# A routed mixture of experts on one core: tiles of 128 rows with the rows stationary, in place of tiles of 256 rows with the weights stationary

### Which function is being tuned?

```python
def _moe2_ref(x, expert_emb, tau, w1, w2):          # N, D, E, F = 3072, 384, 8, 1024
    N, D = x.shape
    E = w1.shape[0]
    xn = x / (np.linalg.norm(x, axis=-1, keepdims=True) + 1e-06)
    en = expert_emb / (np.linalg.norm(expert_emb, axis=-1, keepdims=True) + 1e-06)
    logits = xn @ en.T / tau
    expert_idx = np.argmax(logits, axis=1)
    ...
    gate_w = probs[np.arange(N), expert_idx]
    out = np.zeros((N, D), dtype=np.float32)
    for e in range(E):
        mask = expert_idx == e
        if not mask.any():
            continue
        h = np.maximum(x[mask] @ w1[e], 0.0)
        out[mask] = gate_w[mask, None] * (h @ w2[e])
    return out
```

### What does the change do?

A tile has 128 slots. In the first product the rows of `x` are the stationary operand and 512 weight columns move (four pieces of 128 hidden features at once, in two halves), so the result stands with the rows on the partitions. ScalarE takes the relu into `hrow`, TensorE turns it in four blocks of 128x128 for each half, ScalarE copies the high part out of the turned result and VectorE takes the low rest. The second product is as before, for one group of 128 rows. GpSimd gathers for the tile after the next one, the table's slots have four buffers, and the split of the next expert's weights is placed at other points of the first tile. ScalarE issues the loads of the weights behind all of that tile's work. In the diff the bodies of the old `up` and `down` are left out.

```diff
-    SLOTS = 256
-    SS = SLOTS // P
-    NPR = NF // 2
-    W1, W2 = slice(0, DM), slice(DM, WCOLS)
+    SLOTS = P
+    AHEAD = 4
+    FH = NF // 2
...
+    xg, yo = sb(keep, "xg", [P, DM]), sb(keep, "yo", [P, DM])
+    gh, gl = sb(keep, "gh", [P, KM, P], F32R), sb(keep, "gl", [P, KM, P], F32R)
+    hrow = sb(keep, "hrow", [P, 2, TOK])
...
-    ps_y, ps_t = bank[2:4], bank[6:8]
+    ps_hT, ps_y, ps_x = bank[2:4], bank[4][:, 0:DM], bank[6][:, 0:DM]
...
+            wait_apart(pool, passed["pool"], idxg_ok, g + 1)
+            nc.gpsimd.indirect_dma_start(
+                out=xg[:, :], out_offset=None, in_=xs[:, :],
+                in_offset=bass.IndirectOffsetOnAxis(ap=idx_g[:, 0:1], axis=0)).then_inc(gathered, 16)
...
+        def gather_next(g):
             pool.wait_ge(t_mm, g)
-            wait_apart(pool, passed["pool"], gathered, 16 * SS * g)
-            nc.gpsimd.tensor_copy(idx_g[:, :], tab[:, bass.ds(g % 2, 1), :, 0:1].squeeze(3).squeeze(1)).then_inc(
-                idxg_ok, 1)
-            wait_apart(pool, passed["pool"], idxg_ok, g + 1)
-            for j in range(SS):
-                nc.gpsimd.indirect_dma_start(
-                    out=xg[:, j, :], out_offset=None, in_=xs[:, :],
-                    in_offset=bass.IndirectOffsetOnAxis(ap=idx_g[:, j:j + 1], axis=0)).then_inc(gathered, 16)
+            wait_apart(pool, passed["pool"], gathered, 16 * g)
+            gather(g)
...
         gather(0)
+        gather_next(1)
         with pool.Fori(0, first_tile(pool, E2)) as g:
-            gather(g + 1)
-            pool.wait_ge(yo_ok, g + 1)
-            wait_apart(pool, passed["pool"], out_ok, 16 * SS * g)
-            nc.gpsimd.tensor_copy(idx_s[:, :], tab[:, bass.ds(g % 2, 1), :, 0:1].squeeze(3).squeeze(1)).then_inc(
-                tab_free, 1)
-            wait_apart(pool, passed["pool"], tab_free, g + 3)
-            for j in range(SS):
-                nc.gpsimd.indirect_dma_start(
-                    out=out[:, :], out_offset=bass.IndirectOffsetOnAxis(ap=idx_s[:, j:j + 1], axis=0),
-                    in_=yo[:, j, :], in_offset=None, bounds_check=N - 1,
-                    oob_is_err=False).then_inc(out_ok, 16)
+            gather_next(g + 2)
...
+        def row_half(g, half):
+            act.wait_ge(c_s1, 2 * g + half + 1)
+            nc.scalar.activation(hrow[:, half, :], ps_h[half][:, :], ACT.Relu).then_inc(c_row, 1)
+
+        def high_half(g, half):
+            act.wait_ge(c_th, 2 * g + half + 1)
+            nc.scalar.activation(hh[:, half, :], ps_hT[half][:, :], ACT.Copy).then_inc(c_hi, 1)
+
+        def weight_high(e, par, f):
+            act.wait_ge(rawT_in[f], 16 * (e + 2))
+            nc.scalar.activation(wh[1 - par][:, f, :], rawT[:, f, :], ACT.Copy).then_inc(wh2_ok, 1)
+
+        def load_raw(e, f):
+            act.wait_ge(w2_ok, NF * e + f + 1)
+            act.dma_start(rawT[:, f, :], w_top[bass.ds(e + 2, 1), f].squeeze(0)).then_inc(rawT_in[f], 16)
...
         def tile(g, e, par, more, load):
...
+            if more:
+                for f in range(2):
+                    weight_high(e, par, f)
+            row_half(g, 0)
+            high_half(g, 0)
+            row_half(g, 1)
+            split_x(g + 1)
+            if more:
+                weight_high(e, par, 2)
+            high_half(g, 1)
+            if more:
+                for f in range(3, NF):
+                    weight_high(e, par, f)
             if load:
-                load_raw(e, NF - 2)
+                for f in range(NF):
+                    load_raw(e, f)
...
+        def low_half(g, half):
+            dve.wait_ge(c_hi, 2 * g + half + 1)
+            nc.vector.tensor_tensor(hl[:, half, :], ps_hT[half][:, :], f32(hh[:, half, :]),
+                                    ALU.subtract).then_inc(c_lo, 1)
+
+        def weight_low(e, par, f):
+            dve.wait_ge(wh2_ok, NF * e + f + 1)
+            nc.vector.tensor_tensor(wl[1 - par][:, f, :], rawT[:, f, :], f32(wh[1 - par][:, f, :]),
+                                    ALU.subtract).then_inc(w2_ok, 1)
+
+        def gated(g):
+            dve.wait_ge(c_y, g + 2)
+            dve.wait_ge(out_ok, 16 * g)
+            nc.vector.tensor_scalar(yo[:, :], ps_y, tab[:, bass.ds(g % AHEAD, 1), 1:2].squeeze(1), None,
+                                    ALU.mult).then_inc(yo_ok, 1)
+
         def tile(g, e, par, more):
+            if more:
+                for f in range(2):
+                    weight_low(e, par, f)
+            low_half(g, 0)
+            split_x(g + 1)
+            if more:
+                weight_low(e, par, 2)
+            low_half(g, 1)
+            if more:
+                for f in range(3, 5):
+                    weight_low(e, par, f)
+            gated(g)
+            if more:
+                for f in range(5, NF):
+                    weight_low(e, par, f)
...
+        def up(half, par, kk, part):
+            x = gl if part == 2 else gh
+            w = wl[par] if part == 1 else wh[par]
+            return nc.tensor.matmul(ps_h[half][:, :].rearrange("p (f n) -> p f n", f=FH), x[:, kk, :],
+                                    w[:, FH * half:FH * half + FH, kk * P:kk * P + P],
+                                    start=(kk == 0 and part == 0), stop=(kk == KM - 1 and part == 2))
+
+        def turn(g, half):
+            pe.wait_ge(c_row, 2 * g + half + 1)
+            for i in range(FH):
+                cols = slice(P * i, P * i + P)
+                last = nc.tensor.transpose(ps_hT[half][:, cols], hrow[:, half, cols], identR[:, :])
+            last.then_inc(c_th, 1)
+
+        def down_high(g, half, par):
+            pe.wait_ge(c_hi, 2 * g + half + 1)
+            for i in range(FH):
+                f, toks = FH * half + i, slice(P * i, P * i + P)
+                nc.tensor.matmul(ps_y, hh[:, half, toks], wh[par][:, f, W2], start=(f == 0), stop=False)
+                nc.tensor.matmul(ps_y, hh[:, half, toks], wl[par][:, f, W2], start=False, stop=False)
+
+        def down_low(g, half, par):
+            pe.wait_ge(c_lo, 2 * g + half + 1)
+            for i in range(FH):
+                f, toks = FH * half + i, slice(P * i, P * i + P)
+                last = nc.tensor.matmul(ps_y, hl[:, half, toks], wh[par][:, f, W2], start=False, stop=(f == NF - 1))
+            return last
 
         def expert(pe, e, par, more, load):
             start, end = first_tile(pe, e), first_tile(pe, e + 1)
             wait_apart(pe, passed["pe"], w2_ok, NF * e)
             with pe.Fori(start, end) as g:
                 pe.wait_ge(g_ok, g + 1)
-                up(g, 0, par)
-                for q in range(1, NPR):
-                    up(g, q, par)
-                    if q == NPR - 1:
-                        transposes(g + 1)
-                    down(g, q - 1, par)
-                down(g, NPR - 1, par)
+                for kk in range(KM):
+                    for part in range(3):
+                        last = up(0, par, kk, part)
+                last.then_inc(c_s1, 1)
+                for step in range(3 * KM):
+                    if step == 5:
+                        turn(g, 0)
+                    last = up(1, par, *divmod(step, 3))
+                last.then_inc(c_s1, 1)
+                transposes(g + 1, False)
+                pe.wait_ge(yo_ok, g + 1)
+                down_high(g, 0, par)
+                turn(g, 1)
+                down_low(g, 0, par)
+                down_high(g, 1, par)
+                down_low(g, 1, par).then_inc(c_y, 1)
 
         pe.wait_ge(r_start, 1)
         pe.wait_ge(wlT_ok, NF)
-        transposes(0)
+        transposes(0, True)
         top_experts(expert)(pe)
```

More of the change, by code:

```diff
@@ L45, in program @@
     NS = N // P
-    SLOTS = 256
-    SS = SLOTS // P
-    NPR = NF // 2
-    W1, W2 = slice(0, DM), slice(DM, WCOLS)
+    SLOTS = P
+    AHEAD = 4
+    FH = NF // 2
+    W2 = slice(DM, WCOLS)
     SPT = E1 * NF
@@ L85, in program @@
     starts = sb(keep, "starts", [P, 16], I32)
-    tab = sb(keep, "tab", [P, 2, SS, 2])
-    idx_g, idx_s = sb(keep, "idx_g", [P, SS], I32), sb(keep, "idx_s", [P, SS], I32)
+    tab = sb(keep, "tab", [P, AHEAD, 2])
+    idx_g, idx_s = sb(keep, "idx_g", [P, 1], I32), sb(keep, "idx_s", [P, 1], I32)
     hh, hl = sb(keep, "hh", [P, 2, TOK], F32R), sb(keep, "hl", [P, 2, TOK], F32R)
@@ L114, in program @@
         wh1, wl1 = sb(late, "wh1", [P, NF, WCOLS], F32R), sb(late, "wl1", [P, NF, WCOLS], F32R)
-        xg = sb(late, "xg", [P, SS, DM])
-        gh, gl = sb(late, "gh", [P, 2, KM, SLOTS], F32R), sb(late, "gl", [P, 2, KM, SLOTS], F32R)
-        yo = sb(late, "yo", [P, SS, DM])
     soft_words = (RB + 2 * WB) * WCOLS + (4 * (KM + 1) + 2 + 3 * KM) * TOK + 2 * DM
@@ L199, in program @@
     t_mm, gh_ok, g_ok = sem("t_mm"), sem("gh_ok"), sem("g_ok")
-    c_s1, c_hi, c_lo, c_y, yo_ok, idxs_ok, out_ok = (sem("c_" + n) for n in
-                                                     ("s1", "hi", "lo", "y", "yo_ok", "idxs_ok", "out_ok"))
```

(67 more changed lines are left out.)

### Where does the old version spend its time?

How to read it: one execution, slowest core, us unless ns; L and a number is a source line. 1 busy time by engine, 2 the same in 40 slices (tenths; PEclk the granted TensorE clock), 3 DMA queues, 4 the chain that set the end, 5 groups by cost and what they waited for, 6 DMA issues and landing times. The chain is left out here.

```text
span 1406.3 us, 31038 instructions
## 1 busy us (share of the span) xinstructions
PE 1308.1 (93%) x12720; PEld 1126.9 (80%) x12721; DVE 710.9 (51%) x1169; ACT 488.7 (35%) x840; POOL 575.5 (41%) x612
## 2 busy tenths in 40 slices
PE   5879999999999999999999999999995699999996
PEld 5758888877878877887778878887784599999996
DVE  8736664457544574636645365224623324636342
ACT  2313442434323442343423433334432213424231
POOL 2373334833367434753349333444541122222221
PEclk7789999999999999999999999999997799999998
DMA  7062225523345244533243332453440224525210
GB/s 253 25 208 85 74 76 151 189 75 65 117 121 177 82 79 135 171 117 60 74 128 109 99 69 76 110 198 108 98 164 35 85 73 129 168 90 176 90 32 23
DMA packets 67646, 154.57 MB, mean 110 GB/s; under 512 B 10900, under 2 KB 26705, under 8 KB 66120
## 3 DMA queue, kind: packets, MB, share of 16 engines
q1 hardware_dynamic: 54760, 121.38, 29.7%
q10 hardware_dynamic: 7776, 20.06, 4.5%
q0 software_dynamic: 4992, 11.44, 2.8%
HBM read 140.57 MB, written 11.48 MB: 108 GB/s over the span
## 5 line engine op out<-in xcount | busy, mean ns | idle before, releaser
L453 POOL TENSOR_TENSOR wsl<-raw,wsh 128x768 fp32r<-128x768 f32 x134 | 247.1, 1845 | 457.2 <-ACT wsh L571 457.1
L831 DVE SCALAR_TENSOR_TENSOR hl<-bank,hh 128x512 fp32r<-128x512 f32 x192 | 132.5, 690 | 421.5 <-ACT hh L575 418.8
L575 ACT ACTIVATE hh<-bank 128x512 fp32r<-128x512 f32 x192 | 114.8, 598 | 581.8 <-PE bank L1254 581.8
L1265 PE MATMUL bank<-hh,wsh 128*128 128x512 f32 x576 | 238.3, 414 | 2.3 <-DVE tmp L861 1.9
L1252 PE MATMUL bank<-xhl,wsh 128*128 128x512 f32 x576 | 225.5, 392 | 10.7 <-DVE wsl L836 8.7
L1266 PE MATMUL bank<-hh,wsl 128*128 128x512 f32 x576 | 227.7, 395 | 0.0
L1267 PE MATMUL bank<-hl,wsh 128*128 128x512 f32 x576 | 227.5, 395 | 0.0
L1253 PE MATMUL bank<-xhl,wsh 128*128 128x512 f32 x576 | 224.9, 390 | 0.4 <-issue 0.4
L1254 PE MATMUL bank<-xhl,wsl 128*128 128x512 f32 x576 | 224.8, 390 | 0.0
L571 ACT ACTIVATE wsh<-raw 128x768 fp32r<-128x768 f32 x192 | 160.7, 838 | 24.7 <-DMA raw<-in_w_soft 24.5
L1252 PEld LDWEIGHTS bank<-xhl,wsh 128*128 128x128 f32 x576 | 108.8, 189 | 34.4 <-DVE wsl L836 9.1
(11 more groups left out here) (209 smaller groups left out, 2106.8 us busy)
## 6 DMA issues: line engine op xcount, KB each, us to landing
raw<-in_w_soft SPq DMA_DIRECT2D x192, 384.0 KB
rawT<-in_w_top ACTq DMA_DIRECT2D x48, 384.0 KB, 3.7
QP<-in_q SPq DMA_DIRECT2D x12, 512.0 KB, 9.7
pb<-p_scratch SPq DMA_DIRECT2D x24, 256.0 KB, 3.8
rawT<-in_w_top SPq DMA_DIRECT2D x16, 384.0 KB, 6.3
kT<-in_k SPq DMA_DIRECT2D x5, 1024.0 KB, 7.1
vN<-in_vn SPq DMA_DIRECT2D x6, 768.0 KB, 7.9
kN<-in_kn SPq DMA_DIRECT2D x6, 768.0 KB, 9.4
```

The lines of the kernel that those rows point to most:

```text
L453: nc.gpsimd.tensor_tensor(wsl[:, n % WB, :], raw[:, n % RB, :], f32(wsh[:, n % WB, :]), ALU.subtract).then_inc(wlp_ok, 1)
L575: nc.scalar.activation(hh[:, n % 2, :], ps_h[n % 2][:, :], ACT.Relu).then_inc(hi_ok, 1)
L831: nc.vector.scalar_tensor_tensor(out=hl[:, n % 2, :], in0=ps_h[n % 2][:, :], scalar=0.0, in1=f32(hh[:, n % 2, :]), op0=ALU.max, op1=ALU.su ...
L1265: nc.tensor.matmul(o, wsh[:, w, cols], hh[:, n % 2, :], start=(f == 0), stop=False)
```

### What were the times without the change?

| what | before |
| --- | --- |
| time, median of 3 runs | 1398.41 us (1397.18 to 1401.68) |
| span of the profiled execution | 1406.3 us |
| TensorE busy over the span | 1308.1 us (93%) |
| matmuls of line 1549 (first product, high with high) | 384 |
| first turn of gathered rows in the second mixture | 1101.46 us |
| from 1240 to 1260 us: TensorE, VectorE, ScalarE, GpSimd busy | 20.00, 5.03, 3.27, 6.11 us; granted clock 1.00 |
| from 1280 to 1300 us: TensorE, VectorE, ScalarE, GpSimd busy | 19.38, 12.68, 9.14, 4.79 us; granted clock 1.00 |
| last scatter issued by GpSimd | 1397.67 us |

### What was predicted before the run?

The prediction took TensorE to bound the second mixture and summed -17 (padding) + 6 (waits within tiles) + 12 (waits for weight pieces) - 4 (start and tail) = -3 us, about 1395 us, range 1382 to 1409.

### What happened to the run time?

About level: a run takes 0.24% more time than it did.

The changed kernel takes 1400.71 us (median of 20 runs, 1396.83 to 1405.18); the kernel before, run beside it, 1396.74 us (1394.26 to 1401.73). The ratio is 1.0024, with a 95% interval of 1.0014 to 1.0035: slower by about 3.4 us, a quarter of a per cent.

A forecast was written before the change was run, and what follows sets the result against it.

The forecast's parts named there:

- TensorE bounds the stage: Second mixture, from about 1101 us: TensorE busy nearly throughout at clock 1.00; a tile costs 17.5 us before, 9.4 after.
- 0.2 for waits: Per tile, second turn, ScalarE's copy and first low products nearly cancel, leaving 0.2 us of wait, 6 us in all.
- padding pays: Second mixture: 16 tiles hold 4,096 slots for 3,072 rows; 28 tiles of 128 at 9.4 us make 263 us, 17 less.
- ScalarE would wait for VectorE's last low piece: Expert's first tile: ScalarE waits before issuing loads, about 2 us beyond the next tile's first relu; six times, 12 us.
- the start and the tail give 4 us: Start and tail of the stage lose one gather, one scatter and half a split: 4 us saved.
- gathers stay hidden: Gathers of rows in the second mixture should stay hidden; no time was added for them.
- The strongest way to slower: 29 or more tiles, each 9.6 us, with the same waits: 1405 us; slower overall had chance 0.30.

### Why the prediction missed

The measured cause first. The smaller tiles gave 16.7 us (27 of 9.81 us in place of 16 of 17.60) and the shorter start and tail about 5; the second tile of six experts took back 20.4, and the expert with one tile and its successor 6.2. The second tiles are long because ScalarE issues the loads of the weights for the expert after the next at the end of an expert's first tile, each load behind a wait for VectorE's low piece of the weights. VectorE begins its last three low pieces only behind the first tile's gating (the product with the gate, which follows the tile's last matmul), and so ScalarE comes to the second tile's first relu 4.55 us or more into it in place of 2.28; TensorE, which now has to turn that relu's result in the middle of the first product, stands for about 2 us. With only the last three of the eight loads moved into the second tile, behind its two relus, the kernel took 1382.86 us, 0.9886 of the kernel before, and the six tiles 60.2 us in place of 79.2. No run moved VectorE's three pieces ahead of the gating instead. The Trainium skill ("DMA: Bandwidth & Descriptors", Anatomy of one DMA — SWDGE (gpsimd) path) says that a DMA's semaphore wait is done by the issuing engine's sequencer before dispatch, not by the DMA engines; the section is on GpSimd's path, and the trace agrees for ScalarE's: the relu behind the three issues starts after 3.16 us idle, released by VectorE's weight piece.

Step by step:

- That TensorE bounds the stage, and a tile costs the sum of its spacings: right. Before, 17.60 us against 17.5 forecast; after, 9.81 against 9.4 plus 0.2 for waits.
- That padding pays, 28 tiles likely and 27 to 29 possible: 27 came, which with the 9.81 gives 16.7 us less. The forecast had 17 - 6 = 11 less. The 6 us more are luck: one tile fewer than 28 is worth 9.8 us, and tiles 0.2 us dearer than forecast took about 6 of it back, while the tiles before were dearer by 1.6 us in all.
- That ScalarE would wait for VectorE's last low piece and hold the second tile six times, at 2 us each, 12 us: the mechanism was right, and TensorE's waits of this kind are 11.6 us, 1.83 to 2.19 each. The step that failed is the price of such a wait: the term was 12 us, and the second tiles measured 20.4 over steady ones. What the term lacked is the clock. In four of the six tiles TensorE's granted clock fell to its half level after the gap: with the gap filled by matmuls into an unused bank the clock stayed at 1.00, those four tiles were shorter by about 1.55 us each, and the six took 73.0 us in place of 79.2, so the clock cost 6.2. The wait itself is the 12.8 us between these 73.0 and the 60.2 with the three loads moved, and 1.3 more, mostly changes of expert, stay with the wait gone.
- What had no term at all: the expert with a single tile. Its 9.8 us don't cover the split of the next expert's weights: VectorE is busy 10.29 us there, with three of its eight pieces behind the gating, TensorE waits 4.3 us for them, and the tile behind it ran at a mean clock of 0.85: 6.2 us. In the kernel before, with tiles of 17.6 us, TensorE never waits for the split. No run here changed this wait; its cause is read from the trace alone, its clock share too.
- That the start and the tail give 4 us: they gave 5.2, of which 3.1 from the first gather to the first product and 2.1 behind the last gating. The first tile and the changes of expert gave another 1.2.
- That gathers stay hidden: right; after the first, no wait of TensorE for a gather is in the list of waits.
- The strongest way to slower that the prediction named was 29 tiles, at 1405 us. It wasn't that: with 27 tiles the kernel was still slower.

Summed: the forecast was -3 us, and the account of the traces gives +3.5. Tiles were 6 us better, and start, tail and changes of expert 2; second tiles were 8 and the single-tile expert 6 worse. 1400.7 lies within the range of 1382 to 1409, but on the other side of the kernel before.

The price of the turns themselves, read by leaving them out (relu straight into the second product's operand, so another result): 1354.62 us. 31 us of the 46 are 27 tiles at 1.16 us, the other 15 are second tiles that no longer wait as long: the relu is as late as ever, but nothing asks for it in the middle of the first product. So neither the late relu nor the turns alone make the second tiles this long. That was foreseen only in its first part; the expectation for that run held the second-tile wait at 2 us and missed by 15.

### What carries over to other kernels?

When a tile gets shorter, look again at everything that happens once per group of tiles (here the split and the loads of the next expert's weights): its length didn't change, and the time to hide it in nearly halved (17.6 to 9.8 us). Don't let an engine that feeds TensorE issue loads behind a wait for another engine ahead of its next feeding operation; put them behind that operation. And price a gap of TensorE at more than its own length where a clock drop may follow it.

### What did the runs show of the hardware?

The half clock followed four of six gaps of 1.83 to 2.19 us in otherwise solid matmuls, and not the other two: the granted clock over the tile was 0.87 to 0.88 in the four (13.4 to 14.2 us long) and 1.00 in the two (11.85 and 11.86 us). The length of the gap alone does not decide it here: one gap of 1.83 us was followed by the half clock, two others of 1.83 us were not. With the turns left out, six gaps of 0.59 to 0.95 us were not followed by it (the second tiles took 9.47 to 9.84 us). Nor did the fall come at a fixed distance. In the second expert's tile, TensorE was at work again from 1159.55, its matmuls of 512 columns stood 0.23 us apart until 1160.99, and only the turns and products behind them, until about 1164.6, were at half speed (0.66 granted over 1159.55 to 1164.14). In the first expert's tile the matmuls of 512 columns were 0.43 us apart from the second behind the turn on. With matmuls in the gap the drop never came.
